# Folding rows onto their mirror rows before a Fourier transform, with a new order of loads and of the two transforms

**Profile.** The page is one execution under the profiler, slowest core; times in us unless marked ns, Lnnn a source line. Parts: engine busy times, 40 slices in busy tenths (PEclk is TensorE's granted clock), DMA queues, the critical chain, the costliest instruction groups (busy, mean ns, idle before and its releaser), DMA issues.

```text
span 1112.4 us, 17722 instructions
## 1 busy us (share of the span) xinstructions
PE 1089.9 (98%) x6100; PEld 948.8 (85%) x6100; DVE 393.1 (35%) x778; ACT 489.9 (44%) x1078; POOL 669.0 (60%) x597
## 2 busy tenths in 40 slices
PE   4999999999999999999999999999999999999998
PEld 3888887668999999899998996899999999999897
DVE  5898995345323222232232114233112121121211
ACT  5777775123443444344433433344434434444432
POOL 6578985433666666566665662465655665566564
PEclk9999999999999999999999999999999999999999
DMA  9769876801000000000000431000000000000000
GB/s 268 206 206 233 224 181 158 275 17 48 1 1 1 1 1 1 1 0 0 0 0 0 133 126 45 1 1 29 1 1 29 1 29 0 0 28 0 29 1 29
DMA packets 34219, 64.01 MB, mean 58 GB/s; under 512 B 3494, under 2 KB 12712, under 8 KB 34152
## 3 DMA queue, kind: packets, MB, share of 16 engines
q1 hardware_dynamic: 34072, 62.84, 19.8%
q10 hardware_dynamic: 80, 0.29, 0.1%
HBM read 44.25 MB, written 4.72 MB: 44 GB/s over the span
## 4 chain that ended last, share of the span: by engine, by line
PE 96%; DMA 2%; DVE 1%; SPq 1%; issue 0%; POOL 0%; ACT 0%; DVEq 0%; POOLq 0%
PE banks_ps L501 36%; PE banks_ps L515 36%; PE banks_ps L269 5%; PE banks_ps L400 4%; PE banks_ps L1144 4%; PE banks_ps L349 3%; PE banks_ps L1163 2%; PE banks_ps L639 2%; PE banks_ps L530 1%; DMA q_mask<-q_pair 1%; PE banks_ps L343 1%; PE banks_ps L1166 1%; PE banks_ps L421 1%; SPq L699 1%; PE banks_ps L1132 0%; DMA raw<-kq 0%
## 5 line engine op out<-in xcount | busy, mean ns | idle before, releaser
L555 POOL TENSOR_TENSOR w_lo<-w_raw,w_hi 128x512 fp32r<-128x512 f32 x192 | 248.8, 1296 | 266.5 <-ACT w_hi L551 266.5
L586 DVE SCALAR_TENSOR_TENSOR h_lo<-banks_ps,h_hi 128x384 fp32r<-128x384 f32 x192 | 107.0, 557 | 545.3 <-ACT h_hi L582 545.3
L564 POOL TENSOR_TENSOR w_lo<-w_raw,w_hi 128x512 fp32r<-128x512 f32 x192 | 247.4, 1289 | 42.5 <-ACT w_hi L560 41.2
L501 PE MATMUL banks_ps<-inT_hi,w_hi 128*128 128x384 f32 x768 | 260.6, 339 | 0.0
L501 PE MATMUL banks_ps<-inT_hi,w_lo 128*128 128x384 f32 x768 | 258.7, 337 | 0.0
L501 PE MATMUL banks_ps<-inT_lo,w_hi 128*128 128x384 f32 x768 | 257.8, 336 | 0.0
L515 PE MATMUL banks_ps<-w_hi,h_lo 128*128 128x512 f32 x576 | 227.8, 396 | 0.0
L515 PE MATMUL banks_ps<-w_lo,h_hi 128*128 128x512 f32 x576 | 227.4, 395 | 0.0
L515 PE MATMUL banks_ps<-w_hi,h_hi 128*128 128x512 f32 x576 | 224.9, 390 | 0.0
L582 ACT ACTIVATE h_hi<-banks_ps 128x384 fp32r<-128x384 f32 x192 | 94.5, 492 | 265.2 <-PE banks_ps L501 265.2
L560 ACT ACTIVATE w_hi<-w_raw 128x512 fp32r<-128x512 f32 x192 | 121.0, 630 | 155.5 <-PE banks_ps L515 155.5
(11 more groups left out here) (98 smaller groups left out, 1104.4 us busy)
## 6 DMA issues: line engine op xcount, KB each, us to landing
raw<-kq SPq DMA_DIRECT2D x32, 576.0 KB, 5.5
v_sb<-v_tiles SPq DMA_DIRECT2D x16, 320.0 KB, 5.8
k_mask<-k_pair SPq DMA_DIRECT2D x32, 144.0 KB, 4.3
q_mask<-q_pair SPq DMA_DIRECT2D x32, 144.0 KB, 5.0
w_raw<-w1a SPq DMA_DIRECT2D x16, 256.0 KB, 5.6
w_raw<-w2a SPq DMA_DIRECT2D x16, 256.0 KB, 5.7
w_raw<-w1b SPq DMA_DIRECT2D x16, 256.0 KB, 2.6
w_raw<-w2b SPq DMA_DIRECT2D x16, 256.0 KB, 2.9
```

What stands on the lines that cost most here:

```text
L501: m = nc.tensor.matmul(hid_ps[r][:, 0:CN], a[:, r, kd, :], b[:, parity, kd, :], start=kd == 0 and b is inT_hi and a is w1_hi, stop=kd == K ...
L555: nc.gpsimd.tensor_tensor(w1_lo[:, slab % 2, :, :], w1_raw[:, slab, :, :], w1_hi[:, slab % 2, :, :].bitcast(F32), ALU.subtract).then_inc(w ...
L564: nc.gpsimd.tensor_tensor(w2_lo[:, slab % 2, :], w2_raw[:, slab, :], w2_hi[:, slab % 2, :].bitcast(F32), ALU.subtract).then_inc(w2_lo_done, 1)
L586: nc.vector.scalar_tensor_tensor(h_lo[:, slab % 2, :], hid_ps[slab % 2][:, 0:CN], 0.0, h_hi[:, slab % 2, :].bitcast(F32), ALU.max, ALU.sub ...
```

**Old kernel.**

| what | value |
|---|---|
| time, median of three | 1114.34 us |
| profiled execution | 1114.33 us, span 1112.4 us |
| granted TensorE clock | 1.0 |
| TensorE busy | 1089.9 us, 98% |
| GpSimd busy, whole span; 100 to 150 us | 60%; 43.63 of 50 us |
| ScalarE, VectorE busy | 44%, 35% |
| DMA share, 100 to 150 us; 250 to 260 us | 0.94; 0.00 |
| first matmul starts | 14.57 us |
| transforms, first matmul | 190.67 us |
| layers, first matmul | 269.61 us |

**Task.**

```python
def _attn_ref(q, k, v):          # (4, 8, 576, 64) each
    scores = q @ k.T / sqrt(64)  # masked: block of 64 rows sees earlier blocks and its own
    return softmax(scores) @ v

def _moe_ref(x, w_ch1, w_ch2):   # x: (4, 576, 512)
    u = x + np.real(np.fft.fft(np.fft.fft(x, axis=1), axis=2))
    un = (u - mean(u)) / np.sqrt(var(u) + 1e-6)
    return u + np.maximum(un @ w_ch1, 0.0) @ w_ch2      # 512 -> 2048 -> 512

def _moe2_ref(x, U, V, w_ch1, w_ch2):
    u = x + (x.T @ U @ V).T                             # mixes the 576 rows, rank 32
    return u + np.maximum(u @ w_ch1, 0.0) @ w_ch2
```

**Modification.** Three things change. The 576 rows are folded onto their mirror rows (row s with row 576 - s) on top of the fold of columns, so the first transform has three row tiles (64, 128, 97) where it had five. For this, five transfers of each batch bring the upper rows to the partitions of their mirror rows (rows inside the upper blocks of 64 are held in reversed order from the start), and GpSimd folds in two levels, with the transfers between them. Of the operand loads, two are issued ahead of the first copies instead of four and two loads of values. The first transform of all four batches comes ahead of the second transform of any, and the rows of the last pair of heads are transposed behind the first Nyquist sum.

```diff
+FT = 3
...
+def fold_rows(t):
+    return (HD, P, HALF - HD - P)[t]
+
+
+def token_order():
+
+
+    order = np.arange(S)
+    for c in range(4, S // HD):
+        a = max(HD * c, HALF)
+        order[a:HD * c + HD] = order[a:HD * c + HD][::-1].copy()
+    return order
+
+
...
     ang = 2 * np.pi * (np.outer(s, k) % S) / S
-    seq = np.zeros((2, P, NT, HALF), np.float32)
-    for t in range(NT):
-        rows, a = tile_rows(t), tile_start(t)
+    seq = np.zeros((2, P, FT, HALF), np.float32)
+    for t in range(FT):
...
-        x_att = sb("x_att", [P, PAIRS, NT, P], stack=early)
+        x_att = sb("x_att", [P, PAIRS, FT, P], stack=early)
+        fold_mid = sb("fold_mid", [P, PPB, NT, P], stack=early)
+        fold_rev = sb("fold_rev", [P, PPB, FT, P], stack=early)
...
+        y_late = [sb(f"{name}_late", [P, 2, 2 * S], stack=transform) for name in ("y_even", "y_odd")]
+        y_early = [sb(f"{name}_early", [P, 2, 2 * S], stack=transform) for name in ("y_even", "y_odd")]
+        y_even, y_odd = ((y_early[n], y_late[n]) for n in range(2))
...
             if b > 1 and q == 0:
                 dve.wait_ge(xf_in, XF_DMAS[b - 2])
-                dve.wait_ge(folded, FOLD_STEPS * (b - 1))
+                dve.wait_ge(folded, FOLD_STEPS * (b - 2) + FOLD_LEVEL)
...
-        FOLD_PARTS = (NT + 1) // 2
-        FOLD_STEPS = 4 * FOLD_PARTS + 2
+        FOLD_LEVEL = 8
+        FOLD_STEPS = FOLD_LEVEL + 7
+        FOLD_SLOTS = 7
         FOLD_FROM = 13
+        REVERSE_DMAS = 5
         XF_DMAS = [16 * n for n in (9, 14, 23, 28)]
...
+                def reverse(b):
+                    if b == 0:
+                        sp.wait_ge(cleared, 1)
+                    sp.wait_ge(folded, FOLD_STEPS * b + FOLD_LEVEL)
+                    for dst, src in ((fold_rev[1:HD + 1, :, 0:2, :], fold_mid[0:HD, :, 3:5, :]),
+                                     (fold_rev[0:1, :, 0:2, :], fold_mid[P - 1:P, :, 3:5, :]),
+                                     (fold_rev[HD + 1:P, :, 1, :], fold_mid[HD:P - 1, :, 3, :]),
+                                     (fold_rev[HD + 1:fold_rows(2) - 1, :, 0, :], fold_mid[fold_rows(2):P, :, 2, :]),
+                                     (fold_rev[1:HD, :, 2, :], fold_mid[HD:P - 1, :, 4, :])):
+                        sp.dma_start(dst, src).then_inc(reversed_in, 16)
...
                 load_head(0)
                 load_head(1)
-                load_head(2)
-                load_values(0)
-                load_head(3)
-                load_values(1)
                 for u in range(UNITS):
                     copy_high(u)
+                    if u == 0:
+                        load_values(0)
+                        load_head(2)
+                    if u == 1:
+                        load_head(3)
+                        load_values(1)
...
+                    b, n = divmod(u - FOLD_FROM, 2 * PPB)
+                    if b >= 0 and n == 2:
+                        reverse(b)
...
                 flatten(B - 2)
                 flatten(B - 1)
+                reverse(B - 1)
...
                 def fold(b, n):
                     q = PPB * b
-                    if n == 2 * FOLD_PARTS:
-                        low, high = x_raw[:, b % 2, 0:2, :, 0], x_raw[:, b % 2, 2:4, :, 0]
-                        nc.gpsimd.tensor_tensor(x_att[:, q + 1:q + 3, :, 0], low, high, ALU.subtract
-                                                ).then_inc(folded, 1)
-                        nc.gpsimd.tensor_tensor(x_att[:, q:q + 4:3, :, 0], low, high, ALU.add).then_inc(folded, 1)
-                        return
-                    part, level = divmod(n, 2)
-                    tiles = slice(2 * part, min(2 * part + 2, NT))
-                    mid = fold_mid[:, :, 0:tiles.stop - tiles.start, :]
+                    x = x_raw[:, b % 2, :, :, :]
+                    att = x_att[:, q:q + PPB, :, :]
+                    lower = fold_mid[:, :, 0:FT, :]
+                    upper = fold_rev[:, :, ::-1, :]
                     if n == 0:
                         pool.wait_ge(norm_done, PPB * (b + 1))
-                    if b or n:
-                        pool.wait_ge(folded, FOLD_STEPS * b + 2 * n)
-                    if level == 0:
-                        low, high = x_raw[:, b % 2, 0:2, tiles, 1:P], x_raw[:, b % 2, 3:1:-1, tiles, P - 1:0:-1]
-                        sums, differences = mid[:, 0:2, :, 1:P], mid[:, 2:4, :, 1:P]
+                        nc.gpsimd.tensor_tensor(fold_mid[:, 0:4:3, :, 0], x[:, 0:2, :, 0], x[:, 2:4, :, 0], ALU.add
+                                                ).then_inc(folded, 1)
+                        nc.gpsimd.tensor_tensor(fold_mid[:, 1:3, :, 0], x[:, 0:2, :, 0], x[:, 2:4, :, 0], ALU.subtract
+                                                ).then_inc(folded, 1)
+                    if n < 3:
+                        tiles = (slice(3, 5), slice(1, 3), slice(0, 1))[n]
+                        low, high = x[:, 0:2, tiles, 1:P], x[:, 3:1:-1, tiles, P - 1:0:-1]
+                        nc.gpsimd.tensor_tensor(fold_mid[:, 2:4, tiles, 1:P], low, high, ALU.subtract
+                                                ).then_inc(folded, 1)
+                        nc.gpsimd.tensor_tensor(fold_mid[:, 0:2, tiles, 1:P], low, high, ALU.add).then_inc(folded, 1)
+                    elif n == 3:
+                        pool.wait_ge(reversed_in, 16 * REVERSE_DMAS * (b + 1))
+                        for a, c, op in ((0, 2, ALU.add), (2, 3, ALU.subtract), (3, 4, ALU.add)):
+                            nc.gpsimd.tensor_tensor(att[:, a:c, :, 0], lower[:, a:c, :, 0], upper[:, a:c, :, 0], op
+                                                    ).then_inc(folded, 1)
+                        nc.gpsimd.tensor_tensor(lower[:, 0:2, :, 1:P], lower[:, 0:2, :, 1:P], upper[:, 0:2, :, 1:P],
+                                                ALU.add).then_inc(folded, 1)
+                    elif n == 4:
+                        nc.gpsimd.tensor_tensor(lower[:, 2:4, :, 1:P], lower[:, 2:4, :, 1:P], upper[:, 2:4, :, 1:P],
+                                                ALU.subtract).then_inc(folded, 1)
+                        pool.wait_ge(folded, FOLD_STEPS * (b + 1) - 2)
                     else:
-                        low, high = mid[:, 0:4:2, :, 1:P], mid[:, 1:4:2, :, P - 1:0:-1]
-                        sums, differences = x_att[:, q:q + 4:2, tiles, 1:P], x_att[:, q + 1:q + 4:2, tiles, 1:P]
-                    nc.gpsimd.tensor_tensor(differences, low, high, ALU.subtract).then_inc(folded, 1)
-                    nc.gpsimd.tensor_tensor(sums, low, high, ALU.add).then_inc(folded, 1)
+                        low, high = lower[:, 0:4:2, :, 1:P], lower[:, 1:4:2, :, P - 1:0:-1]
+                        if n == 5:
+                            nc.gpsimd.tensor_tensor(att[:, 0:4:2, :, 1:P], low, high, ALU.add).then_inc(folded, 1)
+                        else:
+                            nc.gpsimd.tensor_tensor(att[:, 1:4:2, :, 1:P], low, high, ALU.subtract
+                                                    ).then_inc(folded, 1)
+                            pool.wait_ge(folded, FOLD_STEPS * (b + 1))
+                    if n == 2:
+                        pool.wait_ge(folded, FOLD_STEPS * b + FOLD_LEVEL)
 
                 for u in range(UNITS):
                     split(u)
                     b, n = divmod(u - FOLD_FROM, 2 * PPB)
-                    if b >= 0 and n <= 2 * FOLD_PARTS:
+                    if b >= 0 and n < FOLD_SLOTS:
                         fold(b, n)
-                        pool.wait_ge(folded, FOLD_STEPS * b + 2 * n + 2)
-                for n in range(UNITS - FOLD_FROM - 2 * PPB * (B - 2), 2 * FOLD_PARTS + 1):
+                for n in range(UNITS - FOLD_FROM - 2 * PPB * (B - 2), FOLD_SLOTS):
                     fold(B - 2, n)
-                for n in range(2 * FOLD_PARTS + 1):
+                for n in range(FOLD_SLOTS):
                     fold(B - 1, n)
...
+                act.wait_ge(norm_done, PAIRS)
+                for g in range(B // 2):
                     for j in range(FPG):
                         n = FPG * g + j
...
                                                     -1.0, None, ALU.mult).then_inc(ev_odd, 1)
 
+                for g in range(B // 2):
                     for j in range(FPG):
                         n = FPG * g + j
-                        even, odd = psum[4 + j % 2], psum[6 + j % 2]
+                        if not g and j in (5, 6, 7):
+                            dve.wait_ge(u_high_done, j - 4)
+                            dve_stats(dve, j - 5, j - 5, j - 5)
+                        even, odd = psum[4 + (g + j) % 2], psum[6 + (g + j) % 2]
...
                 pe.wait_ge(tables_in, 32)
                 for g in range(B // 2):
 
                     pe.wait_ge(folded, FOLD_STEPS * (2 * g + 2))
-                    pe.wait_ge(norm_done, PAIRS)
                     mid = x_att[:, :, :, :].rearrange("p (b q) t c -> p b q t c", q=PPB)
-                    if g:
```

(106 more changed lines are left out.)

**Estimate beforehand.** TensorE was taken to bound the kernel where the change acts, but not alone. The terms, -20 - 3.5 - 1.8 + 12.5 + 2.5 + 1.5 + 1.5, gave about -7.3 us: 1107 us, range 1099 to 1112.

**Outcome.** The kernel now needs 4.5% more time.

The changed kernel takes 1164.33 us, the median of four runs (1162.29 to 1165.82), against 1114.43 us before: a ratio of 1.0446, 95% interval 1.0424 to 1.0467. The forecast was 1107 us.

A forecast was written before the change was run, and what follows sets the result against it.

The forecast's parts named there:

- slow refill: First transform, after TensorE's stall for VectorE's eviction: getting back to pace adds 1.5 us.
- The chain of reasons before it: First transform: small tables queue behind the last batch's reversal, so TensorE runs five groups, then stalls 12.5 us for eviction.
- The term for attention: During attention: longer folding and more copies may cost 1.5 us.
- this danger: Folding pairs: reversals delay GpSimd and operand copies about 1 us in each of ten; with longer stall, 1120 us; slower 0.06.
- The gain at the start: Start of attention: with two loads ahead of the first copies, not six, first scores come 3.5 us earlier.
- The gain of the change itself: First transform: three row tiles instead of five take about two fifths of twice 25.3 us, 20 us, off the path.
- The 2.5 us charged for GpSimd's work: Between the second transform's halves: three weight subtractions and variances take GpSimd some 6 us, 2.5 us charged to TensorE.

**Why the prediction was wrong.**

The forecast was 7.3 us less; the kernel took 49.9 us more (1164.3 us).

**The main cause: a gap on TensorE took its clock, and the work behind the gap did not bring it back.** In the middle of the first transform TensorE idled from 212.85 to 226.37 us, its granted clock fell from 1.00 to 0.50, and the rest of both transforms then ran at 0.50 for 93 us. A group of six matmuls took 3.48 us instead of 1.85 at full clock, a tile of the second transform 2.73 instead of 1.50: over 11 groups, one Nyquist sum, 18 tiles and three transposes some 43 us. Two runs show that it was the clock. With matmuls of unused result in the whole gap, so that nothing else waited less, the clock stayed at 1.00 through the first transform and the time fell from 1164.3 to 1133.5 us. With the gap left as it was and 8.5 us of added matmuls on rounded operands (the kind that the layers use) behind it, the clock came back within these and stayed through the first transform, and the time was 1138.7 us (one run), in spite of the added work.

The Trainium skill says on its page "TensorE: Matmul & The Clock Gate", in Part 1, that the throttled state is the default and activity releases it. The fall in idle time agrees with this trace; the release only in part: TensorE was busy without a gap at 0.50 from 226 to 319 us, while behind the same gap the added matmuls had the clock back within some 4 us.

**The step that failed** was therefore the last term of the prediction's sum, 1.5 us for a "slow refill" behind the stall that it foresaw on TensorE. It priced the way back to full pace at less than two microseconds. The measured price was 43 us, and 1.6 us in the layers. The chain of reasons before it held: the small tables do stand in the queue behind the last batch's reversal, TensorE does run five groups and then wait for VectorE's eviction, which needs a table; 12.5 us was forecast, 13.5 measured. The size of the idle stretch matters little: with unused matmuls over all but 3.6 us of it the clock fell as well, and the time was 1155.6 us (one run).

**The term for attention, 1.5 us for longer folding and more copies, was mis-sized**: the 15 pairs behind the first took 170.9 us instead of 158.6, and 10.8 of that went when the reversals of the first three batches were left out (1152.1 us in all). The prediction had named this danger, reversals that hold up GpSimd and the queue of operand copies by about 1 us in each of ten pairs. It came in two long pairs (17.7 and 15.1 us instead of 10.9). Ahead of the first, five reversals take 4.3 us of the one queue and nine flattening transfers 6.7 us behind them; the operand copies leave only then. In the two pairs TensorE waits 7.5 us for such copies and runs at half clock behind each wait. GpSimd's wait for the reversal is not what holds the copies: with its second level of folds moved behind one more head the kernel took 1162.8 us, the long pairs stayed, and the copy of a head that was split by 91.2 us still left at 98.3 us. How much of the delay is the queue's turn, and how much the slower landing among so many transfers (in the median 7.9 us for a copy of queries between 84 and 110 us, 5.5 without the reversals), was not separated.

**The gain at the start, 3.5 us, was lost.** The prediction expected the first scores earlier because fewer loads stand ahead of the first copies. TensorE does start 4.9 us earlier, at 9.64 us, but stands still for 3.25 us at the second head, whose scores then still go at the slow pace of the start, and the first pair's output rows come 0.7 us later than before. It seems that fewer loads ahead moved the wait from the first head to the next. This is read from the traces; no run put the loads back alone.

**The gain of the change itself is there, and smaller than forecast**: 20 us were expected from three row tiles for five; at full clock a group takes 1.85 us instead of 2.83, so 16 groups and two Nyquist sums give 17.7 us, as a matmul costs 0.31 us instead of 0.28. The 2.5 us charged for GpSimd's work between the halves of the second transform cannot be seen at half clock; with the gap filled, at full clock, the wait was 3.3 us.

What the order did was not separated from the place of the tables. With the order of before and the tables ahead of the last reversal the first transform had no gap, but the kernel was not saved: four runs took 1123.1 to 1150.7 us. GpSimd's additions for the second transform then stood behind the last batch's fold, which waits 9.9 us for its reversal, and in the profiled run, of 1148.4 us, a gap of 6.75 us in the second transform cost the clock again.

Adding up the profiled executions: 13.0 us in attention, then in the transforms 43 of half clock and 13.5 of gap, less 17.7 of work and 1.8 of short waits now hidden (37 net), and 1.6 in the layers: 51.6 us.

**What to carry to other kernels.**

Price a new idle stretch of TensorE by the work that follows it, not by its length: look in the granted clock of the windows for whether such work has ever come back to full clock from a half-clock start, and if not, count it twice. A transfer put into the middle of a longer chain (fold, reversal, fold) also shifts everything behind it in the same queue and in the same engine's program; follow each of these to the next thing that TensorE waits for. Where a kernel fills every microsecond of its critical engine, a change that takes work off it may open gaps that were covered.

**What the runs showed of the hardware.**

The clock's return differed more than its fall. Behind gaps of 13.5, 3.6 and 6.75 us ahead of the transforms' float32 matmuls it stayed at 0.50 for some 97, 78 and 76 us of work. Behind the 13.5 and the 6.75 us it came back only some 4 us into the layers, but behind the 3.6 us at 302.8 us, still in the second transform, 8 us ahead of the layers. Later in the second transform, behind waits of 3.3 us, it was back after some 9 us in the kernel with the filled gap and some 4 us in the one with the added matmuls behind the gap; in attention, and in those added matmuls on rounded operands, within 4 to 6 us. The float32 matmuls of the transforms ran at 1.00 for some 79 us in the kernel before, so they keep a full clock that they find, and at times they regain one. What in them decides whether it comes back, and when, was not settled. The same kernel with the order of before took between 1123 and 1151 us, with mean granted clocks from 0.986 to 0.959: its time moved with its clock.
